# Zero products moved ahead of the diagonal products, and an earlier exit of tile 0's first sums from PSUM

**Profile.** One profiled execution on the slowest core, in us unless ns is written; L12 is line 12 of the kernel. 1 busy time (PEld: TensorE's weight loads), 2 busy tenths in 40 slices (PEclk: granted clock), 3 DMA queues, 4 the chain that ended last, 5 costly groups with the idle time before them and its releaser, 6 DMA issues.

```text
span 2222.7 us, 52766 instructions
## 1 busy us (share of the span) xinstructions
PE 2215.6 (100%) x19466; PEld 1830.7 (82%) x19466; DVE 1802.8 (81%) x2925; ACT 1450.0 (65%) x2563; POOL 1.7 (0%) x9
## 2 busy tenths in 40 slices
PE   9999999999999999999999999999999999999999
PEld 7888888888888888888888888888888888888887
DVE  8977888778887788887888878888778887788876
ACT  7766666666666666666666666666666666666665
POOL 0000000000000000000000000000000000000000
PEclk9999999999999999999999999999999999999999
DMA  3101001011010110001100011000110110100100
GB/s 124 47 27 33 24 23 28 24 33 33 14 28 24 33 33 17 26 24 33 33 17 26 24 33 33 17 26 24 33 33 17 27 30 26 33 24 24 28 17 25
DMA packets 37301, 65.39 MB, mean 29 GB/s; under 512 B 4512, under 2 KB 8736, under 8 KB 37280
## 3 DMA queue, kind: packets, MB, share of 16 engines
q1 hardware_dynamic: 36768, 64.57, 10.5%
q10 hardware_dynamic: 512, 0.54, 0.1%
HBM read 19.21 MB, written 12.58 MB: 14 GB/s over the span
## 4 chain that ended last, share of the span: by engine, by line
PE 99%; DMA 0%; ACT 0%; issue 0%; ACTq 0%; DVE 0%; DVEq 0%
PE h_ps L264 45%; PE y_ps L264 30%; PE rest_ps L264 20%; PE h_ps L263 1%; PE y_ps L263 1%; PE rest_ps L263 1%; PE rest_ps L329 0%; DMA x_raw_first<-x_first 0%; PE y_ps L363 0%; PE rest_ps L363 0%; ACT act L438 0%; ACT sum_low L490 0%; ACT g_hi L446 0%; DVE y L844 0%; ACTq L547 0%
## 5 line engine op out<-in xcount | busy, mean ns | idle before, releaser
L263 PE MATMUL h_ps<-inp,win_hi 64*128 64x512 f32 x3072 | 1022.1, 386 | 1.0 <-ACT act L438 1.0
L264 PE MATMUL h_ps<-inp,win_hi 64*128 64x512 f32 x3072 | 1022.1, 386 | 0.0
L446 ACT ACTIVATE g_hi<-g 128x512 fp32r<-128x512 f32 x1024 | 636.0, 633 | 332.7 <-DVE g L734 185.1
L263 PE MATMUL y_ps<-g_hi,wout 64*128 64x512 f32 x2040 | 787.5, 386 | 0.0
L264 PE MATMUL y_ps<-g_hi,wout 64*128 64x512 f32 x2040 | 787.5, 386 | 0.0
L438 ACT ACTIVATE act<-h_ps 128x512 f32<-128x512 f32 x1024 | 554.1, 593 | 353.2 <-PE h_ps L264 349.6
L739 DVE TENSOR_TENSOR g_lo<-g,g_hi 128x512 fp32r<-128x512 f32 x1024 | 686.9, 690 | 107.1 <-ACT g_hi L446 65.0
L264 PEld LDWEIGHTS h_ps<-inp,win_hi 64*128 64x128 f32 x3072 | 565.2, 184 | 118.6
L264 PE MATMUL h_ps<-inp,win_lo 64*128 64x512 f32 x1536 | 592.6, 386 | 0.0
L263 PE MATMUL h_ps<-inp,win_lo 64*128 64x512 f32 x1536 | 592.6, 386 | 0.0
L263 PEld LDWEIGHTS h_ps<-inp,win_hi 64*128 64x128 f32 x3072 | 565.2, 184 | 2.3 <-issue 1.4
(11 more groups left out here) (78 smaller groups left out, 2260.1 us busy)
## 6 DMA issues: line engine op xcount, KB each, us to landing
inp<-inp SPq DMA_DIRECT2D x126, 256.0 KB, 3.7
x_raw<-x_tiles SPq DMA_DIRECT2D x32, 259.0 KB, 3.2
out_tiles<-y SPq DMA_DIRECT2D x31, 256.0 KB, 2.0
x_raw_rest<-x_rest SPq DMA_DIRECT2D x31, 131.0 KB, 3.1
out_tiles<-y_rest SPq DMA_DIRECT2D x31, 128.0 KB, 2.3
stage_in<-w_in_a SPq DMA_DIRECT2D x4, 384.0 KB, 3.9
stage_out<-w_out_a SPq DMA_DIRECT2D x4, 384.0 KB, 4.3
stage_in<-w_in_b SPq DMA_DIRECT2D x4, 384.0 KB, 3.9
```

What stands on the lines that cost most here:

```text
L263: nc.tensor.matmul(banks[0][:, :], left[0], right[0], start=start, stop=stop)
L264: return nc.tensor.matmul(banks[1][:, :], left[1], right[1], start=start, stop=stop or stop_high)
L446: nc.scalar.activation(g_hi[:, c % RING, :], g[:, c % RING, :], ACT.Copy).then_inc(g_hi_ready, 1)
```

**Timings so far.**

| What | Before |
|---|---|
| Median of three runs | 2224.88 us |
| Profiled execution, its own time | 2224.56 us |
| Its span, first to last instruction | 2222.7 us |
| TensorE (PE) busy | 2215.6 us (100%) |
| VectorE (DVE) busy | 1802.8 us (81%) |
| ScalarE (ACT) busy | 1450.0 us (65%) |
| Chain of work that ended last | PE 99% |
| PE busy in 20 to 40 us | 20.00 of 20.00 us |
| PE busy in 40 to 60 us | 19.32 of 20.00 us |
| PE busy in 60 to 140 us | 80.00 of 80.00 us |

**Reference program.**

```python
def _attn_ref(x, weight):                    # x (4, 4096, 192), weight (8, 7)
    w = softmax(weight)                      # per head, over the 7 taps
    x_unf = x_pad[:, idx, :].reshape(B, S, K, H, group)
    return einsum('hk,bskhg->bshg', w, x_unf).reshape(B, S, D)

def reference(...):
    x = attn_out.reshape(B * S, D)           # 16384 x 192
    r = maximum(x @ w_in_a, 0); x = (r * r) @ w_out_a
    h = x @ w_in_b; return maximum(0.01 * h, h) @ w_out_b
```

**Patch.** Two pairs of zero products move from behind the diagonal products to the front. In phase 1 (layer A of tile 1) the emptying of the sums of tile 0 moves, on ScalarE and on VectorE: from between the activations of pair 1 and its rounding, to between the rounding of pair 0 and the split of a quarter of layer B's weights.

```diff
-WARM_UP = 6
-KEEP_WARM = 5
+WARM_UP = 8
+KEEP_WARM = 3
@@ scalar
-            phase(A, CHUNKS, {1: [lambda: leave_psum(0, CHUNKS)]},
-                  {0: [lambda: split_in_hi(4)],
+            phase(A, CHUNKS, {},
+                  {0: [lambda: leave_psum(0, CHUNKS), lambda: split_in_hi(4)],
@@ vector
-            phase(A, CHUNKS, {1: [lambda: leave_psum(A, 0, 0)]},
-                  {0: [lambda: split_in_lo(4)],
+            phase(A, CHUNKS, {},
+                  {0: [lambda: leave_psum(A, 0, 0), lambda: split_in_lo(4)],
```

**Outcome.** The kernel needs nearly the same time, 0.12% less.

The changed kernel takes 2222.15 us (median; 2222.0 to 2223.65) against 2225.03 us before (2223.05 to 2225.75), 22 runs each: 2.88 us less, where 2.2 us less was forecast (2222.7 us, range 2220.9 to 2224.4). The recorded ratio is 0.9988, 95% interval 0.9983 to 0.9994.

What follows compares the result with a forecast made beforehand. The prediction took TensorE to bound the kernel. Its terms, 1.3 us at the start and 0.9 us at the sums, gave 2.2 us off 2224.88 us: 2222.7 us, range 2220.9 to 2224.4.

Steps and rivals of the forecast that it cites:

- 1.3 us at the start: Before the first input: two more zero pairs bring TensorE's full rate earlier; about 1.3 of 1.9 us kept.
- 0.9 us at the sums: End of phase 0: emptying rest_ps earlier removes TensorE's wait before the first product down; worth 0.8 to 1.0 us.
- VectorE's later squares: After the moved emptying: VectorE's next squares come some 0.4 us later, which nothing on TensorE needs for another 3 us.
- The way to be slower: Before the first products: TensorE idles 0.9 us, falls to the slow rate; 18 pairs end at 18.0 us, total 2226.0 us.

Runs made afterwards that it cites:

- the start alone: Against the kernel before, only the zero pairs move (8 in front, 3 behind), the sums of tile 0 leaving PSUM as before: 2223.14 us, ratio 0.9994.

**Why the prediction was right, and where it was off.**

The forecast was 2222.7 us, in a range of 2220.9 to 2224.4 us, as the sum of 1.3 us at the start and 0.9 us at the sums off 2224.88 us; 2222.15 us was measured. In what follows a product up is one into the 2048 columns of a layer (`up`), a product down one back to 192 (`down`); the first `up` is the first block of them, 18 pairs long.

The main cause. TensorE was idle for about 1 us between the zero products and the first input. Filling that time with two more pairs of zero products brings the engine to its full rate earlier, and by the medians that is the larger share: with the two pairs moved alone the kernel took 2223.14 us instead of 2224.94, 1.80 us less, and with the same eight pairs but the idle time left in place it took 2225.00 us, no less. The earlier exit of tile 0's first sums from PSUM gives the rest: moved alone it took the kernel to 2223.82 us, 1.12 us less. The two add up to 2.92 us; together they measured 2.88. The change as a whole stands clear of the noise (2.88 us, ratio 0.9983 to 0.9994), either half alone does not by its recorded interval; the two shares rest on the traces and on how the executions group, as told below. By the means they are nearly even, 1.30 and 1.09 us, and 2.54 us together.

The start. The forecast was that TensorE would reach its full rate by the time the input lands, that the diagonal products (the eight that convolve the first input) would shrink from 5.4 to about 3.4 us, and that only 1.3 us of it would be kept because the converted input becomes the limit. The trace shows 3.70 us and a first product up at 10.26 us, 1.57 us earlier, that waits for ScalarE's converted input; 1.39 us of it are kept. The mechanism and, for the profiled execution, the size were right.

The term that was undersized is this one against the medians: 1.3 us forecast, 1.80 us measured with the start alone. One profiled execution was taken for the typical one. It took 2224.56 us where the median of 22 runs is 2225.03. With the two pairs moved alone the profiled execution took 2223.08 us, 1.48 us less than that one, and the other 0.3 us are the distance of the two profiled executions from their medians. The moment at which the rate rises scatters. Where TensorE had been idle for about 1 us ahead of the input, the weight loads of the diagonal products fell from 0.34 to 0.19 us between 8.0 and 8.8 us in one trace, near 9.0 in another and after 9.9 in a third; where that time was filled, they had fallen by 5.4, between 6.2 and 6.8, and near 7.1 us. With the gap the times of a kernel lie in two groups, one near 2223.2 and one near 2225.2 us for the kernel before (14 of 55 executions in the lower). With it filled most are in the lower: 10 of 11 with the two pairs moved alone. Over all runs it is 21 of 77 executions with the gap and 38 of 44 without it, a difference far beyond chance. When the input is ready does not explain the groups: in the six profiled executions ScalarE had converted it at 10.03 to 10.30 us, while the first product up started at 10.26 to 12.79 us. The change did not make the best start better. It made the best start the usual one, and that moves the median, which sat in the upper group, by more than the mean: 1.80 against 1.30 us.

The idle time, not the number of zero products, is what held the rate down in these traces: with the idle time kept and eight pairs ahead of the diagonal products the loads fell near 9.0 us, with it filled and the same eight pairs near 7.1 us at the latest. The granted clock reads 1.00 in every one of these stretches and so does not show it; the distance of the pairs does, 0.42 us at the beginning and 0.23 us later, and so do the diagonal products, 0.85 and 0.43 us apart, a factor near two, which is that between TensorE's two levels of 1.2 and 2.4 GHz. The Trainium skill, page "TensorE: Matmul & The Clock Gate", section "Part 1: The HAM clock gate (the "warmup" mystery)", says that the array starts at half rate, that sustained activity releases it, and that the moment varies from run to run because what watches the activity runs free of the kernel's start. These traces agree that the factor is near two and that the moment scatters; that it is this mechanism which makes the two groups is argued from three profiled starts on either side, not shown execution by execution.

The sums. At the first product down of layer A on tile 1 TensorE stood idle for 0.68 us, and the profile named a rounding on ScalarE as what ended it. The forecast was that this was a wrong name, that the wait was for VectorE's emptying of `rest_ps`, one of the PSUM tiles with tile 0's sums, and that its removal would give 0.8 to 1.0 us. The order of time could not settle it: before the restart at 54.66 us the emptying ended at 54.51 and the rounding at 54.57 us. The run does, and the forecast was right: with the sums moved alone the product down starts at 54.79 us, 0.23 us behind the product up at 54.56, while the named rounding is still running (54.62 to 55.86 us for its two chunks). The gain is 1.03 us between the profiled executions before and after and 1.12 us in the medians, a little over the 0.9 us in the sum. VectorE's later squares cost nothing: in the changed kernel TensorE is busy for all 5.00 us from 53 to 58 us, where before it was for 4.32.

Nothing was lost between the two places: the lead was 1.39 us at the end of the first `up` and 1.43 us at the last product up of phase 0.

The way to be slower, that the idle time now standing ahead of the first products up would send TensorE back to the low rate, did not come (the forecast put it at 2226.0 us; its own terms add up to 2226.1). That idle time is 0.26 us instead of the 0.9 us feared, and the products behind it are 0.23 to 0.30 us apart. A longer one, 1.04 to 1.05 us behind the first `up`, left the products behind it 0.31 and then 0.23 to 0.24 us apart in every trace; it came when the engine had run at its full rate for some us, so it does not show what 0.9 us right after the rise would have done.

The two pairs fewer behind the diagonal products matter only at times: with the old sums, eight pairs in front and five behind the kernel took 2223.30 us, 0.16 us more than with three behind, and in its profiled execution, where the diagonal products ended later, the pairs were on the path and the first `up` ended 0.73 us later than with three.

**What to carry to other kernels.**

On a kernel that TensorE bounds, see whether the time before its first data is filled to the end: here 0.85 us more of dummy products (two pairs at 0.42 us) took 1.80 us off the median, while as many products behind a gap were worth nothing. Where a kernel's executions fall into two groups, ask whether a change moves the groups or moves executions between them; one trace shows only one of them. And where a product that needs several things waits, read in the kernel which results it waits for: the rounding that the profile named ended only 0.09 us ahead of the restart, but belonged to the next pair, and the one that the product did need was long done. Then move the operation that is left, and see whether the stall goes.

**What the runs showed of the hardware.**

An idle time of about 1 us on TensorE did not bring the low rate back once the engine ran at its full rate (1.04 us, then pairs 0.31 and 0.23 us apart). Ahead of that rate it did matter: in three traces with 0.86 to 1.21 us of it the rise came between 8.0 and 8.8 us, near 9.0 and after 9.9 us, in three without it (0.31 us at most) by 5.4 us, between 6.2 and 6.8 and near 7.1 us. The granted clock of the profile read 1.00 in the first 4 us, where pairs of 512 columns stood 0.42 us apart. All six traces have a DMA share of 0.93 to 1.00 between 4 and 8 us, and in that stretch they had the diagonal products at 0.43 us or at 0.85 us alike, so the transfers are not what slowed them.
